# Placing and gate values of a routed layer: laid out by token tile in on-chip memory instead of through device memory

### Which function is being tuned?

```python
def _moe_ref(x, modality_id, w_gate, modality_bias, w1, w2):     # x: 2304 x 512, 8 experts, F = 1024
    logits = x @ w_gate + modality_bias[modality_id]
    e_idx = np.argmax(logits, axis=1)
    probs = softmax(logits)
    gate_w = probs[np.arange(N), e_idx]
    for e in range(E):
        mask = e_idx == e
        h = np.maximum(x[mask] @ w1[e], 0.0)
        out[mask] = gate_w[mask, None] * (h @ w2[e])
    return out

def reference(...):
    attn_out = _attn_ref(q, k, v, M_prev, z_prev, beta)          # B, H, S, D = 4, 8, 576, 64
    x = attn_out.transpose(0, 2, 1, 3).reshape(B * S, H * D)
    x = _moe_ref(x, ...)
    return _moe2_ref(x, w_gate2, w1b, w2b)                       # every expert, weights by 8 rounds of scaling
```

### What does the change do?

Two tensors in device memory, two semaphores and SyncE's copies out and back are dropped. VectorE writes `pos` and `gate_t` itself, with 16 small copies that it issues after group 0's work and ahead of group 1's. In batches 0 and 2 a column is copied as it is. Batches 1 and 3 begin in the middle of a token tile, so the lower half of the partitions of a column goes to the upper half of the tile's column, and the other way round.

```diff
@@ -67,8 +67,6 @@
     x_dram = dram("x_tokens", (N, DM), F32)
     y_dram = dram("y_sorted", (MAXG * G, DM), F32)
     src_dram = dram("source_of_place", ((MAXG + 1) * G, 1), I32)
-    pos_dram = dram("place_of_token", (N, 1), I32)
-    gate_dram = dram("gate_of_token", (N, 1), F32)
 
     def persistent(name, shape, dt):
         return stack.enter_context(nc.sbuf_tensor(name, shape, dt))
@@ -1005,8 +1002,6 @@
         s_passed = sem("passed")
         s_idx = sem("sources_in")
         s_scat = sem("scattered")
-        s_out = sem("places_gates_out")
-        s_tok = sem("places_gates_in")
         s_xg = sem("rows_in")
         s_xt = sem("x_psum")
         s_xh = sem("x_hi")
@@ -1040,25 +1035,12 @@
 
             sp.wait_ge(s_xg, 16 * GT)
             c["load_weights"](sp, 0, lambda ch: None, range(DC, 4 * FC))
-
-            for b in range(B):
-                for dst, src in ((pos_dram, posi), (gate_dram, gate)):
-                    sp.dma_start(dst[b * S:b * S + full, :].rearrange("(i p) o -> p (i o)", p=P),
-                                 src[:, b * NI:(b + 1) * NI - 1], allow_slow_non_contiguous=True).then_inc(s_out, 16)
-                    sp.dma_start(dst[b * S + full:(b + 1) * S, :],
-                                 src[0:TAIL, (b + 1) * NI - 1:(b + 1) * NI],
-                                 allow_slow_non_contiguous=True).then_inc(s_out, 16)
-            sp.wait_ge(s_out, 16 * 4 * B)
-            for dst, src in ((pos, pos_dram), (gate_t, gate_dram)):
-                sp.dma_start(dst[:], src.rearrange("(t p) o -> p (t o)", p=P),
-                             allow_slow_non_contiguous=True).then_inc(s_tok, 16)
             with sp.Fori(1, count(sp)) as g:
 
                 c["load_weights"](sp, g, lambda ch: sp.wait_ge(s_wl, NCH * (g - 1) + ch + 1))
 
             for j in range(DC):
                 sp.dma_start(c["dense_raw"][:, j, :], c["w1b"][0, j * P:(j + 1) * P, 0:FH]).then_inc(c["s_wd"][j], 16)
-            sp.wait_ge(s_tok, 32)
 
         @block.gpsimd
         def _(pool):
@@ -1246,9 +1228,23 @@
                     for ch in before_tile(g)[GT]:
                         weights(g, ch)
 
+            def by_token():
+
+                half = P // 2
+                for dst, src in ((pos, posi), (gate_t, gate)):
+                    for b in range(B):
+                        at, of = b * S // P, b * NI
+                        if b % 2 == 0:
+                            v_.tensor_copy(dst[:, at:at + NI - 1], src[:, of:of + NI - 1])
+                            v_.tensor_copy(dst[0:half, at + NI - 1:at + NI], src[0:half, of + NI - 1:of + NI])
+                        else:
+                            v_.tensor_copy(dst[half:P, at:at + NI], src[0:half, of:of + NI])
+                            v_.tensor_copy(dst[0:half, at + 1:at + NI], src[half:P, of:of + NI - 1])
+
             n = count(dve)
             ahead(0, None, True)
             first(0)
+            by_token()
             ahead(1, 0, True)
             first(1)
             with dve.Fori(2, n) as g:
```

More of the change, by code:

```diff
@@ L122, in attention @@
     ident, ones, route, posi, gate, tok, idx = (c[x] for x in ("ident", "ones", "route", "posi", "gate", "tok", "idx"))
-    x_dram, y_dram, src_dram, pos_dram, gate_dram = (
-        c[x] for x in ("x_dram", "y_dram", "src_dram", "pos_dram", "gate_dram"))
+    x_dram, y_dram, src_dram = c["x_dram"], c["y_dram"], c["src_dram"]
     NH = B * H
@@ L977, in routed @@
     ident, route, x_dram, y_dram, src_dram = (c[x] for x in ("ident", "route", "x_dram", "y_dram", "src_dram"))
-    pos, gate_t, pos_dram, gate_dram = (c[x] for x in ("pos", "gate_t", "pos_dram", "gate_dram"))
+    pos, gate_t = c["pos"], c["gate_t"]
     raw, s_w, idx, posi, gate, tok = (c[x] for x in ("weights_raw", "s_w", "idx", "posi", "gate", "tok"))
```

### What did one profiled run look like?

One profiled execution on the slowest core, in us unless ns is written; L12 is line 12 of the kernel. 1 busy time (PEld: TensorE's weight loads), 2 busy tenths in 40 slices (PEclk: granted clock), 3 DMA queues, 4 the chain that ended last, 5 costly groups with the idle time before them and its releaser, 6 DMA issues.

```text
span 2274.2 us, 35472 instructions
## 1 busy us (share of the span) xinstructions
PE 2141.4 (94%) x11845; PEld 1952.5 (86%) x11845; DVE 1439.0 (63%) x2745; ACT 876.3 (39%) x1972; POOL 752.5 (33%) x642
## 2 busy tenths in 40 slices
PE   7999996499995989999999999999999999999999
PEld 6888895499894979888999799998898888999988
DVE  7777764255554586666666666666666666666665
ACT  5666652143432333333333333323333333333332
POOL 3454422211113323323333233333233322333331
PEclk9999997799996999999999999999999999999999
DMA  4422203655532312212222222222122322222220
GB/s 107 123 71 70 55 22 101 122 174 160 173 89 79 102 47 75 75 57 69 62 75 75 84 64 67 75 75 72 59 65 66 102 67 63 60 71 75 75 69 34
DMA packets 163965, 183.33 MB, mean 81 GB/s; under 512 B 86752, under 2 KB 86752, under 8 KB 163808
## 3 DMA queue, kind: packets, MB, share of 16 engines
q1 hardware_dynamic: 157696, 164.02, 25.1%
q0 software_dynamic: 6112, 17.33, 2.5%
HBM read 160.01 MB, written 21.28 MB: 80 GB/s over the span
## 4 chain that ended last, share of the span: by engine, by line
PE 65%; DVE 2%; issue 0%; ACT 0%; ACTq 0%; DVEq 0%
PE c_pso L1551 11%; PE c_pso L1553 11%; PE c_pso L1552 11%; PE c_psp L1499 10%; PE c_psp L1502 10%; PE c_psp L1501 10%; PE c_psl L1477 0%; DVE c_bl L1698 0%; PE c_pst L1469 0%; ACT c_bh L1590 0%; DVE c_al L1675 0%; DVE c_acc L1826 0%; DVE c_hl L1762 0%; DVE c_prob L1752 0%; DVE c_prob L1740 0%
## 5 line engine op out<-in xcount | busy, mean ns | idle before, releaser
L1438 POOL TENSOR_TENSOR c_w2l<-c_w2r,c_w2h 128x512 fp32r<-128x512 f32 x192 | 242.6, 1296 | 976.7 <-ACT c_w2h L1596 976.7
L1499 PE MATMUL c_psp<-c_bh,c_ah 128*128 128x384 f32 x1344 | 454.7, 338 | 6.4 <-DVE c_u3c L1787 6.4
L1551 PE MATMUL c_pso<-c_w2h,c_hh 128*128 128x512 f32 x1152 | 450.3, 391 | 10.3 <-DVE c_acc L1826 9.2
L1502 PE MATMUL c_psp<-c_bh,c_al 128*128 128x384 f32 x1344 | 452.7, 337 | 0.0
L1501 PE MATMUL c_psp<-c_bl,c_ah 128*128 128x384 f32 x1344 | 452.4, 337 | 0.0
L1552 PE MATMUL c_pso<-c_w2l,c_hh 128*128 128x512 f32 x1152 | 450.3, 391 | 0.0
L1553 PE MATMUL c_pso<-c_w2h,c_hl 128*128 128x512 f32 x1152 | 450.3, 391 | 0.0
L1826 DVE SCALAR_TENSOR_TENSOR c_acc<-c_pso,c_prob,c_acc 128x512 f32<-128x512 f32 x264 | 197.9, 750 | 286.7 <-PE c_pso L1553 282.4
L1631 ACT ACTIVATE c_p<-c_psp 128x384 f32<-128x384 f32 x96 | 46.4, 483 | 577.5 <-PE c_psp L1502 577.5
L1551 PEld LDWEIGHTS c_pso<-c_w2h,c_hh 128*128 128x128 f32 x1152 | 217.1, 188 | 56.6 <-DVE c_acc L1826 11.0
L1499 PEld LDWEIGHTS c_psp<-c_bh,c_ah 128*128 128x128 f32 x1344 | 254.4, 189 | 10.7 <-DVE c_u3c L1787 7.0
(11 more groups left out here) (232 smaller groups left out, 3679.9 us busy)
## 6 DMA issues: line engine op xcount, KB each, us to landing
dense_raw<-in_moe_w SPq DMA_DIRECT2D x192, 256.0 KB, 3.8
c_w2r<-in_moe_w SPq DMA_DIRECT2D x192, 256.0 KB, 2.9
weights_raw<-in_moe_w SPq DMA_DIRECT2D x128, 256.0 KB, 3.6
y_sorted<-b_y POOLq DMA_DIRECT2D x24, 256.0 KB, 3.7
y_sorted<-dense_raw SPq DMA_DIRECT2D x7, 768.0 KB, 5.2
out<-c_acc SPq DMA_DIRECT2D x18, 256.0 KB, 2.1
weights_raw<-in_q SPq DMA_DIRECT2D x32, 128.0 KB, 2.4
weights_raw<-in_k SPq DMA_DIRECT2D x32, 128.0 KB, 2.5
```

The source lines that it names most:

```text
L1438: g.tensor_tensor(w2l[:, j, :], w2r[:, j, :], w2h[:, j, :].bitcast(F32), ALU.subtract).then_inc(s_wl, 1)
L1499: t_.matmul(bank, ah[:, i, d, col], bh[:, i, d, :], start=(first and d == 0), stop=False, skip_group_check=True)
L1502: m = t_.matmul(bank, al[:, i, d, col], bh[:, i, d, :], start=False, stop=(d == CH - 1), skip_group_check=True)
L1551: t_.matmul(o, hh[:, f, tok], w2h[:, f, :], start=(q == 0), stop=False)
```

### How long did it take before?

| what | value |
|---|---|
| median of 3 runs | 2272.74 us (2271.78 to 2274.38) |
| the profiled execution's own time | 2275.69 us |
| its span in the trace | 2274.2 us |
| mean granted TensorE clock | 0.971 |
| TensorE matmul busy | 2141.4 us (94%) |
| VectorE busy | 1439.0 us (63%) |
| ScalarE busy | 876.3 us (39%) |
| GpSimd busy | 752.5 us (33%) |
| DMA packets, in all and under 512 B | 163965 and 86752 |

### Faster or slower?

New time over old: 0.9973, so close to no change.

The changed kernel takes 2266.93 us (median of ten runs, 2264.48 to 2269.04) beside 2272.70 us for the kernel before in the same runs. The ratio is 0.9973, with a 95% interval of 0.9963 to 0.9983: faster by 5.8 us, where 30.8 us were forecast. The time lies outside the predicted range.

What follows compares the result with a forecast made beforehand. TensorE was taken to bound the routed layer except at the seam, held by SyncE's trip. 29.3 us less wait plus 1.5 us of clock gave 30.8 us off 2272.7 us: predicted 2242 us, range 2238 to 2250 us.

Steps and rivals of the forecast that it cites:

- What bounds the seam: Between group 0 and group 1, SyncE's trip of places and gates delays group 1's weight loads; TensorE stands 30.10 us.
- The loads land before they are wanted: Group 1's first eight weight chunks, issued right behind group 0's near 388 us, should land before TensorE wants them.
- VectorE's low part: At the seam, VectorE makes the low part of the turned rows, near 0.7 us, ending at 410.7 us; TensorE waits 0.8 us.
- VectorE's copies at 1.4 us: After group 0's work, VectorE makes 16 copies at about 0.09 us each, 1.4 us.
- TensorE reaches the seam near 410 us as before: TensorE's arrival at the seam, 409.87 us before, was kept; its wait there falls from 30.1 us to 0.8 us.
- the 1.5 us of half clock behind the pause: After the seam's pause TensorE ran 12 instructions in 4.00 us at half clock; 2.5 us expected, saving another 1.5 us.
- Nothing later swallows the gain: Behind the seam, no later slack would swallow the gain, as the groups there are bound by TensorE.
- The doubt that was named: GpSimd's 20 scatters of source indices may hold back group 1's weight chunks, leaving part of the pause: 2245 to 2255 us.

### Why was the prediction wrong?

The main cause of the measured outcome (ratio 0.9973, 5.8 us gained): the change takes a pause of 30 us off TensorE's path, but TensorE now loses some 20 us just ahead of it. While GpSimd sends its 20 scatters of source indices (indirect transfers) back to back, TensorE's instructions, and SyncE's, advance one in 0.7 us or slower; this is called the crawl. With these scatters left out (and so with the wrong rows in later groups) the changed kernel takes 2244.8 us (ratio 0.9854) and shows no crawl. In the two profiles it passes the seam, where TensorE goes over from the routed layer's first group of tokens to the second, 19.4 us earlier than with them, and the profiled executions are 19.1 us apart. By the ratios the scatters cost 0.0119, or 27 us of 2273, with 4 to 5 us of uncertainty; the part above 19 us is not explained.

Point by point:

- **What bounds the seam: right.** The prediction said that SyncE's trip (small stores of places and gates to device memory, a wait for all, two reads) holds back the weight loads of group 1 and so TensorE for 30.10 us. In the changed kernel TensorE waits 0.60 us there. With only the wait and the reads back moved to the end of the stage, the kernel before came to 0.9973 (0.9960 to 0.9986), and with the whole trip moved there and no copies to 0.9947 (0.9931 to 0.9964): the gain is that the trip no longer stands ahead of the loads in SyncE's order.
- **The loads land before they are wanted: right in effect.** Their issue is slowed while the scatters run, but TensorE is slowed too, and at the seam it waits 0.60 us, for VectorE's low part, as the prediction had it (0.8 us).
- **VectorE's copies at 1.4 us: too small, without effect.** They took 2.34 us. Behind a copy of 64 partitions the next one started 0.15 to 0.18 us later, behind one of 128 partitions 0.06 to 0.08 us later.
- **TensorE reaches the seam near 410 us as before: wrong, and this is the step that failed.** The sum took the work of group 0 from the profile before, at full rate. TensorE arrived at 430.6 us. From 397.6 to 419.1 us it started 18 matmuls, which at 0.17 us each would have taken 3.1 us, so the crawl cost about 18 us. It also cost the clock: 0.51 was granted between 403 and 419 us, and behind the crawl 15 matmuls took 4.9 us instead of 2.6 us, another 2.3 us. So the 1.5 us of half clock behind the pause, which the prediction counted as saved, were saved there and spent here. The sum is 20.6 us, against 20.7 us (409.9 to 430.6 us) by which TensorE came later. Group 0 also began 2.5 us later in this profile (387.10 against 384.64 us), but it began at full clock, where the kernel before ran its first 16 matmuls at half clock, which gave some 2.2 us back. Among all profiled kernels this start lies between 384.5 and 387.2 us with nothing changed ahead of it.
- **Nothing later swallows the gain: nearly right.** The profiled kernels are 10.9 us apart where the dense layer loads its second set of weights (738.7 and 727.8 us), 8.2 us at its last such load (2206.3 and 2198.1 us) and 8.3 us at the end. The 2.7 us between the first two of these went between 728 and 860 us, in the first part of the dense layer (8.4 us at 859.9 and 851.5 us); no run isolates why.
- **The doubt that was named had the right suspect and the wrong deed.** It said that the scatters might hold back the weight chunks, and priced that at 2245 to 2255 us. With group 1's loads held until the scatters were done, there was no load left to hold back and the DMA engines were 1% busy (410 to 420 us), and TensorE crawled all the same (2268.1 us).

Why did the kernel before, with the same 20 scatters, lose nothing to them? Its profile shows no crawl up to 409.87 us, when TensorE came to its pause, 22.1 us after the first scatter. In the eight profiled kernels that do crawl, TensorE began to crawl 7 to 18 us after the first scatter. One of them had the very same instructions up to there (the wait and the reads back moved behind the loads) and crawled from 400 us on. So the beginning varies, and what sets it is open, as is whether the kernel before crawls in some of its executions. At its seam that would cost nothing: a TensorE that arrives at 430 us instead of 410 us still waits until 439.97 us for the weights. The pause could hide what the changed kernel shows. Taking it away removed 29.5 us of wait, the crawl and its clock added some 20.6 us ahead of it, and about 9 us were left at the seam (439.97 to 431.19 us).

What of the transfers makes the crawl is narrowed down, not settled. It is not the weight loads (held back until the scatters are done: crawl, 2268.1 us), not their number (two in flight: crawl, 2266.6 us), not the layout of memory (that of the kernel before kept, only the trip moved: crawl, 2263.4 us), not writes into device memory (4-byte reads in their place: crawl, 2264.6 us), and it does not outlast them by much (half of the scatters: 2251.2 us, the last one issued at 399.8 us, crawl over by 402.6 us). What remains is GpSimd's run of indirect transfers, with its many small packets. The Trainium skill, "DMA: Bandwidth & Descriptors", section "SWDGE vs HWDGE vs iDMA", says that GpSimd writes the descriptors of its DMAs in software while SyncE's are made by hardware. No run here shows by what road that reaches TensorE's and SyncE's instruction streams, nor whether the recording of the profile has a part in it.

Late fetching of TensorE's instructions looks like the plain explanation. The trace speaks against it. The blocks of 16 KB in queue q8 (85 in 1.39 MB) keep step with TensorE: the next one comes 2 to 4 us behind the seam in the kernel before, in the changed one and in the one without scatters, whose seams lie 28 us apart. In the changed kernel one was fetched between 390 and 392 us and the next between 434 and 436 us, and each took about 1 us of one DMA engine:

```profile
q8 instruction: 1, 0.02, 3.0%
```

None of this queue was under way in the crawl. The other queue of instructions, q14, had one block between 402 and 403 us, but with the loads held back none from 400 to 418 us, where TensorE crawled. The Trainium skill, "Runtime: NRT & Kernel Launch", section "Instruction fetch mechanics", says that instructions come in blocks of 16 KiB, fetched while the block before is executed; the sizes in queue q8 agree, and by that rule the block for the crawl's instructions had been there since 392 us at the latest.

### What carries over to other kernels?

Before a wait is priced as gain, ask when the engine would arrive without it and what else runs in that stretch: a wait can hide a second loss that no row shows, because the engine was not needed then. An engine whose gaps are put down to "issue", in equal steps, and a register operation of 700 ns instead of 29 ns on another engine, point to a hindrance of the instruction streams themselves, for which the neighbours in time have to be taken away one by one. Here the next gain lies in the run of 20 indirect transfers beside TensorE's work (leaving it out was worth up to another 1.2%; moving it behind group 1's loads brought nothing, 0.9967, as the crawl came later and the gather of group 2 then waited 11.44 us), not in the weight loads.

### What did the runs show of the hardware?

- While GpSimd sent 20 indirect DMAs of up to 128 elements of 4 bytes, TensorE and SyncE advanced in steps of 0.7 us. Scatters and gathers both did it. On TensorE it began 7 to 18 us after the first transfer (in the kernel before not within 22 us), and it was over 2 to 4 us after the last had been issued. On SyncE it was seen 1.2 us after the first one in the changed kernel, and not at all in the stores from 407.9 to 411.6 us of the kernel whose wait and reads back were moved.
- It did not need traffic: the DMA engines were 1% to 2% busy in stretches of two of the runs that crawled.
- GpSimd itself did not slow down: its scatters started 1.2 to 1.7 us apart, most of them 1.27 us, in the changed kernel and in the kernel before, which did not crawl.
- TensorE's granted clock fell to its lower level in the crawl (0.50 to 0.51, of the two levels 1.2 and 2.4 GHz), although matmuls kept coming every 0.7 to 2.8 us. In the changed kernel they followed each other again from 419.07 us, and the clock was back at full by 424 us.
- On VectorE a copy of 64 partitions to the other half of the partitions took 0.16 to 0.17 us, no longer than a copy of 128 partitions in place, but the next instruction started 0.17 to 0.18 us after it had begun, against 0.06 to 0.08 us. Behind a copy of 64 partitions in place it was 0.15 to 0.16 us, so most of this comes with the 64 partitions and not with the move.
